# Fused attention and two feed-forward layers: another order of the first groups, and a split last product block

### Which function is being tuned?

```python
# q, k, v: (4, 8, 768, 64) f32; n_global = 8, n_local = 96
scores = scale * q @ k.T + alibi_bias          # per batch and head
keep = is_global | ((rel >= 0) & (rel < n_local))
a = softmax(where(keep, scores, -1e9))
x = (a @ v) as (3072 tokens, 512)
h = x @ w_in;            x = (h * cos(h)) @ w_out          # 512 -> 2048 -> 512
h = maximum(x @ w2_in, 0); out = (h * h) @ w2_out          # 512 -> 2048 -> 512
```

### What was edited?

- The q rows of groups 0 to 2 are issued by ScalarE's queue, and the k rows by SyncE. Transposes of groups 0 and 1, the scores of group 0 and its minima stand ahead of the branch. Groups 1 and 3 have their transposes in bank 7, and transposes of a group stand before the scores of the one before.
- The loads of `w_in` start later and are spread: one at groups 1, 2, 4, 6, 8, 10, and one behind them, where before two came at once and one in each of groups 1 to 5. GpSimd's splits follow.
- For the first nine groups (`HALVED`) VectorE scales two of the four pieces of a group and GpSimd the other two.
- At the hand-over to layer 1 the scores and minima of group 11 are moved ahead of the first `pair`, the third hidden product has bank 1, and cosine and gate of the first two products are interleaved with the rest.
- In the last product block the last four of eight steps are done for the left half first and then for the right half. The left half's sum and store no longer wait for the right one's products. The last store's four transfers are issued half by SyncE and half by ScalarE.

```diff
+        HALVED = AHEAD - 2
+        W_IN_BESIDE = {1: 0, 2: 1, 4: 2, 6: 3, 8: 4, 10: 5}
 # SyncE
+                        if i == 0 or G >= 3:
+                            sp.dma_start(raw[:, G % 3, i, :, D * h:D * h + D], rows.rearrange("(t p) d -> p t d", p=P))\
+                              .then_inc(qk_loaded[G % 3], 16)
...
+            load_values(0)
+            load_qk(3)
             def window():
-                load_values(0)
-                for m in range(2):
-                    load_w_in(m)
                 for G in range(AHEAD):
-                    load_qk(G + 3)
                     if G:
+                        load_qk(G + 3)
                         load_values(G)
-                        if G < EARLY + 1:
-                            load_w_in(G + 1)
+                    if G in W_IN_BESIDE:
+                        load_w_in(W_IN_BESIDE[G])
...
-            store_out(8 * DUOS - 1)
+            store_out(sp, 8 * DUOS - 1, (0, 1))
 # GpSimd
-                for u in range(4):
+                for u in range(2 if G < HALVED else 4):
...
-                    if G < EARLY:
-                        split_in(G)
+                    if G >= 2 and G % 2 == 0:
+                        split_in(G // 2 - 1)
 # TensorE
             transpose_qk(0)
+            transpose_qk(1)
+            scores(0)
             def window():
-                for G in range(AHEAD - 1):
+                for G in range(1, AHEAD - 1):
+                    transpose_qk(G + 1)
                     scores(G)
-                    transpose_qk(G + 1)
...
                 up(2, True)
+                scores(AHEAD)
...
+                        if t < DUOS - 1 or k < 6 or i < 4:
+                            down_fold(t, k, i)
+            for s in range(2):
+                for i in range(4, FOLDS):
+                    down_fold(DUOS - 1, 6, i, (s,))
 # ScalarE
+            for G in range(3):
+                b, r, j = place(G)
+                for h in range(2):
+                    rows = q[b, 2 * j + h, PAD * r:PAD * r + PAD]
+                    act.dma_start(raw[:, G, 1, :, D * h:D * h + D], rows.rearrange("(t p) d -> p t d", p=P))\
+                       .then_inc(qk_loaded[G], 16)
             copy_qk(0)
+            copy_qk(1)
...
+            store_out(act, 8 * DUOS - 1, (2, 3))
 # VectorE
+            def normalise(G):
+                dve.wait_ge(row_inv_ready, G + 1)
+                for u in range(2, 4):
+                    dve.tensor_scalar(probs[:, G % 3, u], probs[:, G % 3, u], row_inv[:, G % 3, u:u + 1], None,
+                                      ALU.mult).then_inc(halves_normed, 1)
+            biases(0)
+            reduces(0)
             def window():
-                biases(0)
                 for G in range(AHEAD - 1):
-                    reduces(G)
+                    if 1 <= G < 3:
+                        invert(G - 1)
+                        normalise(G - 1)
+                    if G >= 1:
+                        reduces(G)
+                    if G >= 3:
+                        invert(G - 1)
+                        normalise(G - 1)
```

More of the change, by code:

```diff
@@ L263, in hidden_bank, with raw_bank @@
         def hidden_bank(F):
-            return 2 + F if F < 2 else 4
+            return (2, 3, 1)[F] if F < 3 else 4
+        def raw_bank(G):
+            return 7 if G in (1, 3) else T_BANK
         n_loaded = sem("n_loaded")
@@ L305, in build @@
         probs_normed = sem("probs_normed")
+        halves_normed = sem("halves_normed")
         probs_turned = sem("probs_turned")
@@ L321, in build @@
         product_done = sem("product_done")
+        left_done = sem("left_done")
         x2_summed = sem("x2_summed")
@@ L372, in qk_count, with normed @@
             return 16 * sum(4 if n <= AHEAD else 8 for n in range(G % 3, G + 1, 3))
+        def normed(G):
+            return 2 * min(G + 1, HALVED) + 4 * max(G + 1 - HALVED, 0)
         def tails(G):
@@ L397, in units, with store_out @@
                             unit(b, j, h, t, UNITS * b + ((2 * j + h) * T + t))
+        def store_out(eng, o, strips=range(4)):
+            t, n = divmod(o, 8)
+            block, half = divmod(n, 2)
+            d, side = ((0, 0), (1, 1), (0, 1), (1, 0))[block]
+            row, col = NT * (2 * t + side), P * (2 * d + half)
+            eng.wait_ge(y_turned, o + 1)
+            for a in strips:
+                at = slice(32 * a, 32 * a + 32)
+                eng.dma_start(out[row:row + NT, col:col + P][:, at].rearrange("(j x) b -> x j b", x=32),
+                              y_out(o)[at].rearrange("x (j b) -> x j b", b=32)).then_inc(out_stored[o % 4], 16)
         block = ctx.enter_context(nc.Block())
@@ L402, in _ @@
         def _(sp):
-            for i, n in enumerate((n_local, n_global)):
-                sp.dma_start(n_words[:, i, :], n.bitcast(I32)[None, :].to_broadcast((P, 2))).then_inc(n_loaded, 16)
             def load_qk(G):
@@ L421, in load_qk @@
                             continue
-                        sp.dma_start(raw[:, G % 3, i, :, D * h:D * h + D], rows.rearrange("(t p) d -> p t d", p=P))\
-                          .then_inc(qk_loaded[G % 3], 16)
+                        if i == 0 or G >= 3:
+                            sp.dma_start(raw[:, G % 3, i, :, D * h:D * h + D], rows.rearrange("(t p) d -> p t d", p=P))\
+                              .then_inc(qk_loaded[G % 3], 16)
             def load_values(G):
@@ L500, in load_y @@
                 else:
-                    for n in qk_loaded:
-                        sp.wait_ge(n, 64)
+                    for G in (1, 2, 3):
+                        sp.wait_ge(qk_loaded[G % 3], qk_count(G))
+                    sp.wait_ge(v_loaded[0], v_count(0))
                 if t == 0:
@@ L514, in store @@
                     sp.dma_start(y_dram[c, :, NT * i:NT * i + NT], y_stage[:, c]).then_inc(y_stored[c], 16)
[L516 to L525, removed]
             def pair(p, window):
@@ L554, in pair @@
                         load_ring(m)
+            for i, n in enumerate((n_local, n_global)):
+                sp.dma_start(n_words[:, i, :], n.bitcast(I32)[None, :].to_broadcast((P, 2))).then_inc(n_loaded, 16)
             for G in range(3):
                 load_qk(G)
+            load_values(0)
+            load_qk(3)
             def window():
-                load_values(0)
-                for m in range(2):
-                    load_w_in(m)
                 for G in range(AHEAD):
-                    load_qk(G + 3)
                     if G:
+                        load_qk(G + 3)
                         load_values(G)
-                        if G < EARLY + 1:
-                            load_w_in(G + 1)
+                    if G in W_IN_BESIDE:
+                        load_w_in(W_IN_BESIDE[G])
                     if G >= AHEAD - 2:
@@ L572, in window @@
                 load_w_out(2)
+                load_w_in(EARLY + 1)
                 load_w_out(3)
@@ L580, in general @@
             def general():
-                sp.wait_ge(qkT_copied, 1)
+                sp.wait_ge(qkT_copied, 2)
                 sp.wait_ge(mask_steps, MASK_STEPS)
@@ L612, in _ @@
                         if i == 0 and n == 5 and t > 0:
-                            store_out(8 * t - 2)
-                            store_out(8 * t - 1)
+                            store_out(sp, 8 * t - 2)
+                            store_out(sp, 8 * t - 1)
                     if t == 0 and i == 0:
@@ L624, in _ @@
                     if j in (38, 46, 54):
-                        store_out(8 * t + (j - 38) // 4)
-                        store_out(8 * t + (j - 38) // 4 + 1)
-            store_out(8 * DUOS - 2)
-            store_out(8 * DUOS - 1)
+                        store_out(sp, 8 * t + (j - 38) // 4)
+                        store_out(sp, 8 * t + (j - 38) // 4 + 1)
+            store_out(sp, 8 * DUOS - 2)
+            store_out(sp, 8 * DUOS - 1, (0, 1))
             for s in out_stored:
@@ L714, in general @@
                 pool.wait_ge(mask_steps, MASK_STEPS)
-                pool.wait_ge(qkT_copied, 1)
+                pool.wait_ge(qkT_copied, 2)
                 pool.iota(gen_dist[:], [[P, T], [-1, S]], base=0, channel_multiplier=1,
@@ L761, in up @@
                     pe.wait_ge(w_in_ready, f + 1)
-                if window and F < 2:
-                    pe.wait_ge(scores_biased, 4 * (AHEAD - 1))
-                if F >= 3:
+                if window and F < 3:
+                    pe.wait_ge(scores_biased, 4 * (AHEAD - 1 + F // 2))
+                if F > 3:
                     pe.wait_ge(h_copied, F)
@@ L779, in down @@
                 if F == 0:
-                    pe.wait_ge(h_copied, 2)
+                    pe.wait_ge(h_copied, 3)
                     if window:
@@ L794, in transpose_qk @@
                 pe.wait_ge(qk_loaded[G % 3], qk_count(G))
-                if G > 0:
-                    pe.wait_ge(qkT_copied, G)
+                if G > 1:
```

(76 more changed lines are left out.)

### What does the profiler show before the change?

The page is one execution under the profiler, slowest core; times in us unless marked ns, Lnnn a source line. Parts: engine busy times, 40 slices in busy tenths (PEclk is TensorE's granted clock), DMA queues, the critical chain, the costliest instruction groups (busy, mean ns, idle before and its releaser), DMA issues.

```text
span 1172.6 us, 18740 instructions
## 1 busy us (share of the span) xinstructions
PE 1142.3 (97%) x5808; PEld 921.8 (79%) x5808; DVE 849.2 (72%) x1700; ACT 716.8 (61%) x1486; POOL 535.1 (46%) x561
## 2 busy tenths in 40 slices
PE   6889999999999999999999999999999999999997
PEld 4668887887788777787887877888888888888886
DVE  6566668888898888888878773467954579644755
ACT  5667778777787878878745443355624456334542
POOL 5468855566655556656534433550015520055300
PEclk9999999999999999999999999999999999999999
DMA  5534436555655565554543235668796677976666
GB/s 138 131 100 109 114 91 187 152 150 168 203 164 154 153 183 173 163 169 138 171 155 124 85 110 180 192 195 261 205 251 193 193 243 210 242 217 194 191 190 134
DMA packets 273485, 198.57 MB, mean 169 GB/s; under 512 B 158560, under 2 KB 197600, under 8 KB 273376
## 3 DMA queue, kind: packets, MB, share of 16 engines
q1 hardware_dynamic: 273376, 197.28, 59.1%
HBM read 155.26 MB, written 41.94 MB: 168 GB/s over the span
## 4 chain that ended last, share of the span: by engine, by line
PE 83%; DVE 6%; ACT 5%; issue 3%; SPq 2%; DMA 1%; POOL 0%; DVEq 0%; ACTq 0%; POOLq 0%
PE psum L919 6%; PE psum L898 6%; PE psum L899 6%; PE psum L900 6%; PE psum L770 6%; PE psum L920 6%; PE psum L921 6%; PE psum L788 6%; PE psum L772 6%; PE psum L771 6%; PE psum L790 6%; PE psum L789 6%; PE psum L823 3%; PE psum L859 3%; PE psum L844 2%
## 5 line engine op out<-in xcount | busy, mean ns | idle before, releaser
L667 POOL TENSOR_SCALAR w_out_hi<-w_out_raw 128x512 fp32r<-128x512 f32 x96 | 70.7, 737 | 233.3 <-PE psum L790 233.0
L682 POOL TENSOR_SCALAR probs<-probs,row_inv 128x232 f32<-128x232 f32 (+1 forms) x192 | 147.1, 783 | 37.0 <-DVE row_inv L1350 37.0
L1166 ACT CAST part<-block 128x512 fp32r<-128x512 f32 x168 | 103.1, 621 | 96.7 <-PE psum L921 83.5
L788 PE MATMUL psum<-g_hi,w_out_hi 128*128 128x512 f32 x384 | 157.7, 411 | 1.0 <-POOL w_out_lo L669 0.6
L1496 DVE TENSOR_TENSOR part<-block,part 128x512 fp32r<-128x512 f32 x168 | 125.8, 771 | 44.9 <-ACT part L1166 44.3
L770 PE MATMUL psum<-x_parts,w_in_hi 128*128 128x512 f32 x384 | 151.1, 393 | 4.7 <-ACT hs L1074 4.1
L740 POOL TENSOR_TENSOR block<-block 128x512 f32<-128x512 f32 x24 | 31.1, 1297 | 268.9 <-ACT block L1128 268.9
L790 PE MATMUL psum<-g_hi,w_out_lo 128*128 128x512 f32 x384 | 150.3, 391 | 0.0
L789 PE MATMUL psum<-g_lo,w_out_hi 128*128 128x512 f32 x384 | 149.8, 390 | 0.0
L772 PE MATMUL psum<-x_parts,w_in_lo 128*128 128x512 f32 x384 | 149.7, 390 | 0.0
L771 PE MATMUL psum<-x_parts,w_in_hi 128*128 128x512 f32 x384 | 149.5, 389 | 0.0
(11 more groups left out here) (110 smaller groups left out, 2443.9 us busy)
## 6 DMA issues: line engine op xcount, KB each, us to landing
part<-w_dram SPq DMA_DIRECT2D x336, 256.0 KB, 2.9
w_out_raw<-in_moe_w_out_dram SPq DMA_DIRECT2D x96, 256.0 KB, 2.8
w_dram<-y_stage SPq DMA_DIRECT2D x64, 256.0 KB, 2.4
vals<-in_v_dram SPq DMA_DIRECT2D x80, 112.0 KB
w_stage<-in_moe_w_in_dram SPq DMA_DIRECT2D x32, 256.0 KB, 3.3
w_dram<-slot SPq DMA_DIRECT2D x32, 256.0 KB, 2.9
y_dram<-y_stage SPq DMA_DIRECT2D x24, 256.0 KB, 3.4
block<-y_dram SPq DMA_DIRECT2D x24, 256.0 KB, 3.9
```

The source lines that it names most:

```text
L788: pe.matmul(to, hi, g_hi[:, F % 3], start=one, stop=False)
```

### How fast was the old version?

| what | value |
|---|---|
| median of three runs | 1172.86 us (1172.49 to 1174.84) |
| the profiled execution | 1174.45 us, its span 1172.6 us |
| busy of the span: PE, DVE, ACT, POOL | 97%, 72%, 61%, 46% |
| PE busy, 0 to 100 us | 81.90 us |
| PE busy, 100 to 1160 us | 1055.39 of 1060 us |
| PE busy, 1160 us to the end | 5.00 of 12.6 us |
| all PE waits for q and k to land, 0 to 100 us | 6.9 us, the longest 5.8 us |
| one output store: issue, and issue to landing (medians) | 0.51 us, 2.1 us |

### What was expected?

TensorE, busy for 1055.39 of 1060 us between 100 and 1160 us, was taken as the bound, leaving only the front and tail to gain. 1172.86 - 3.7 (front) - 2.6 (tail) = 1166.5 us, range 1162.8 to 1169.8 us.

### What happened to the run time?

Faster: a run takes 0.61% less time than it did.

The changed kernel takes 1165.4 us (median of four runs, 1164.72 to 1165.97), the kernel before 1172.67 us beside it. The ratio is 0.9939 with a 95% interval of 0.9927 to 0.9951, so 7.2 us are gained (5.7 to 8.6). The profiled execution of before (1174.45 us) lies 1.8 us above this median, so differences between its trace and the trace after overstate the gain.

The account below looks back on a forecast made before the run.

Parts of the forecast that it names:

- the two ends: Whole kernel: only the first 100 us and the tail behind the last product can give time.
- The step that failed: Front: nine fewer SyncE issues at 0.47 us are 4.2 us, of which 3.7 us were taken as gain.
- The chain of waits: Front, 25 to 43 us: made of SyncE's issues at about 0.47 us each, ending in q rows TensorE waits for.
- The two scalings on VectorE: Front: shorten the way from inverse sums to turned probabilities, but load VectorE by about 7 us, where some 65% busy.
- The rival in the forecast: Front: SyncE's issues slack, VectorE's 7.1 us of new work on the path, 1177.4 us; slower by over 0.2%: chance 0.04.
- the next limit: Front, 30 to 50 us: ScalarE, busy for 8 of 10 us, will soon limit; 3.7 of 4.2 us taken.
- The tail was put at 2.6 us: Behind the last product: 1.4 us from the left half done earlier and about 1.2 us from issues and transfers.
- one sum and one turn left out of the chain: Tail: only one sum and one turn (0.66 + 0.71 us) left behind the last product, 1.4 us gained.
- two issues moved to another queue: Tail: two of four 0.51 us issues on another queue, left half's transfers out of the way, about 1.2 us.

### Why was the prediction right, and what it had wrong?

The main cause of the 7.2 us is time won in the front, where TensorE waited: it stood idle for 14.3 of the first 50 us before and for 11.1 after, and the tail alone gives only 1.8 us. Put together from kernels with one part undone or done alone, the terms are:

- **The hand-over to layer 1, 2.6 us.** In the changed kernel the transposes of group 11 and the scores of group 10 stand in front of group 7's product with the values, which must wait for a part of x anyway, and not behind it. With only this undone (and all scaling on GpSimd) the time rose from 1162.74 to 1165.3 us, and the first product of layer 1 started 4.9 instead of 2.0 us behind the start of that product.
- **The loads, on top of the new order, 4.4 us.** The q rows of the first three groups come by ScalarE's queue, and w_in is loaded and split later. The 4.4 us are without the halved scaling; with it, putting the loads back loses 2.5 us. Done alone on the old kernel the loads give 1.2 us. They work together with the new order, which has group 0's transposes, scores and minima ahead of the branch: the first product with the values starts at 23.5 us with neither, at 22.1 us with the loads alone, at 22.7 us with the new order alone, and at 19.2 us with both. With the new order and the old loads TensorE waits 3.6 us for rows of q after the first ones, with the new loads 0.4 us.
- **The tail, 1.8 us** (0.8 to 2.8) done alone; 2.2 us in its trace.
- **The halved scaling, minus 2.5 us.** With all scaling on GpSimd the kernel took 1162.74 instead of 1165.4 us, and the difference of the ratios is 2.5 us.

The new order and the tail without the loads and the scaling give 5.2 us. Less the tail's 1.8 this leaves 3.4 us for the order: 2.6 of them the hand-over, if it is worth the same there, and 0.8 us for the early start of group 0 and the new interleaving behind the first `up`, which no run separates. In the traces the early start without the new loads shows no gain: group 7's product with the values starts at 49.0 us with it and at 48.8 us with the old front. With 4.4 us for the loads and minus 2.5 us for the scaling the sum is 1.8 + 3.4 + 4.4 - 2.5 = 7.1 us, against 7.2 measured. That it comes out proves nothing: each step goes on from the kernel of the last one, so the sum must end near the measured gain. Each term has an interval of one to two us either way.

Point by point:

- That only the two ends could give time was right: between 100 and 1150 us TensorE is busy for 1046.09 of 1050 us.
- The step that failed is the front's: nine issues of SyncE fewer at 0.47 us, 4.2 us, of which 3.7 would be felt. The front gave 5.4 us (7.2 less the tail), and not for that reason. The chain of waits did lead along SyncE's issues and ended in rows of q, but TensorE's own wait for those rows was 1.1 us, and when only the loads were changed, 1.2 us came. SyncE's issues are a limit only where the rest is quick enough: with the new order and the old loads TensorE waited 3.6 us for later rows of q. The same move also took GpSimd's splits of w_in out of the way of its first scalings: with the old loads and the new order the first one started at 15.27 us, with the new loads at 13.22 us. And the forecast had no term for the hand-over, which gave 2.6 us.
- The two scalings on VectorE were said to shorten the way to the turned probabilities and to load VectorE by 7 us. They loaded it by about that (18 of 423 ns), and the harm was larger than the use. The forecast had VectorE busy for 65% of the stage; from 10 to 20 us it was busy for 8.1 of 10 us already in the kernel before, and for 9.35 us with the new order and all scaling on GpSimd. There the scalings of groups 0 and 1 stand in front of minima, biases and copies. VectorE's copy that TensorE needs came at 20.07 instead of 17.81 us and ScalarE's at 19.04 instead of 17.77 us, TensorE waited 2.3 us, and the granted clock fell to 0.50. With only groups 0 and 1 given back to GpSimd this stall was gone from the trace, but the total was 1163.73 us, and by the ratios only 0.5 of the 2.5 us came back: TensorE then waited 2.7 us for rows of q. The rival in the forecast had SyncE's issues slack and VectorE's 7.1 us of new work on the path, 1177.4 us. It was right in kind on VectorE, but of 7.1 us of work 2.5 were felt, and the loads' gain was not missing.
- ScalarE was expected as the next limit. In the changed kernel its exponentials do lead the chain up to the hand-over, at 9.25 of 10 us busy between 30 and 40 us.
- The tail was put at 2.6 us and gave 1.8 by the runs and 2.2 by the trace. The 1.4 us for one sum and one turn left out of the chain are there (1.3 us in the trace); what was too large is the 1.2 us for two issues moved to another queue and the transfers out of the way, which are 0.9 us in the trace. The Trainium skill (DMA: Bandwidth & Descriptors, Issuing engines are not separate DMA queues) says that issuing from several engines at once only saves the time that the issue itself takes. The trace fits that: on the second queue the transfers were no quicker, ScalarE's two stores took 2.7 us to land, SyncE's 2.0 us.

So the total was right in part by luck, because errors went against each other: the hand-over's 2.6 us were missing, the scaling's minus 2.5 us too, and the loads got 3.7 us for a reason that alone gives 1.2.

One thing was seen beside this. VectorE's pair of biases took 2.10 us while GpSimd split w_in (1.26 us) and 0.98 us while GpSimd was idle, 1.1 us more; beside GpSimd's scalings it took 1.11 and 1.15 us. With the loads as before, two more pairs of biases took 2.11 us beside such splits, and VectorE's pair of scalings took 2.08 instead of 0.71 us. The Trainium skill (SBUF — State Buffer, SBUF: two separate sides) says that VectorE and GpSimd share a pair of ports as an exclusive lock when VectorE's operation uses both pairs of ports, or has two SBUF inputs while GpSimd's reads SBUF: the one that starts first keeps the pair for its whole instruction. The biases have two SBUF inputs, and their timing fits: in the changed kernel they start 0.07 us behind the split and end 0.9 us behind its end, about the time that they take alone. That the scalings use both pairs of ports is not shown, and no run here took the split alone away from the biases.

What stays open: how much of the 2.6 us of the hand-over is the order and how much the lower clock. Four traces have the old order there. In three of them TensorE waited 1.8 to 2.0 us, the clock fell, and the first product of layer 1 came 4.9 us behind the start of group 7's product with the values. In the kernel before with the new tail alone it waited 1.6 us, the clock did not fall, and it was 3.3 us. With the new order it is 2.0 us in five traces and 2.4 us in the sixth. So about 1.3 us are the order and 1.6 us the clock where it falls.

### What carries over to other kernels?

Do not read a long run of issues in the chain as the price of the issues: look first at how long the engine behind them waited for these loads at all (1.1 us here, beside 4.2 us of issues), ask which engine will be waited for once they are gone, and try the part alone. When an in-order engine must wait for a result, put independent work of the next group in front of that wait, above all at a hand-over between stages. Before giving work to an engine to shorten a way, look at how busy it is in exactly those ten microseconds (8.1 of 10 us here), not over the stage (65%).

### What did the runs show of the hardware?

- **TensorE's clock after a short wait.** With the hand-over put back TensorE was busy for 3.14 of the 5 us from 40 us on, and the next stretch ran with a mean granted clock of 0.67, between the two levels of 1.2 and 2.4 GHz; the same eight scores took 1.92 instead of 1.05 us:

```profile
40.00:45.00 5.00, 3.14 (x38) 2.52 (x36) 3.28 (x13) 3.29 (x12) 4.27 (x8) 0.99 0.50 128
45.00:50.00 5.00, 5.00 (x36) 3.96 (x33) 1.98 (x12) 1.46 (x5) 0.00 (x0) 0.67 0.56 121
```

  In the kernel before with the new tail alone TensorE was busy for 3.38 of 5 us at the same point, and the clock stayed:

```profile
45.00:50.00 5.00, 3.38 (x42) 2.88 (x44) 2.66 (x13) 3.27 (x12) 1.96 (x5) 1.00 0.52 120
50.00:55.00 5.00, 5.00 (x32) 3.94 (x30) 2.65 (x12) 3.24 (x11) 1.77 (x4) 1.00 0.50 107
```

  The profiled kernel before has the same front as this one. There TensorE waited 1.96 us instead of 1.56 us in front of the same product and was busy for 2.55 of the 5 us from 45 us on, the next 5 us had a mean granted clock of 0.66, and the first product of layer 1 came at 55.3 instead of 52.1 us. So a wait that costs little in one execution can cost almost its own length again in another.
- **VectorE beside GpSimd.** The same pair of operations (two biases of 128x368) took 0.98 us alone, 1.11 and 1.15 us beside GpSimd's scalings, and 2.10 to 2.11 us beside GpSimd's split, whose longer operation takes 1.26 to 1.43 us (three pairs in two traces).
- **Loads on ScalarE's queue.** With the q rows of groups 0 to 2 on ScalarE's queue these six loads took 3.8 us to land (median), beside six that SyncE issued for k at the same time. Where SyncE issued all of them in turn, a load of q took 2.4 us in the first 20 us. TensorE's first transpose began at 6.3 instead of 5.8 us.
